# Banded attention and two MoE layers on one core: VectorE takes the reciprocal of step w+1 ahead of the bias and maximum of step w+2

**Trace summary.** How to read it: one execution, slowest core, us unless ns; L and a number is a source line. 1 busy time by engine, 2 the same in 40 slices (tenths; PEclk the granted TensorE clock), 3 DMA queues, 4 the chain that set the end, 5 groups by cost and what they waited for, 6 DMA issues and landing times.

```text
span 782.0 us, 11550 instructions
## 1 busy us (share of the span) xinstructions
PE 758.8 (97%) x4218; PEld 613.9 (79%) x4218; DVE 375.7 (48%) x851; ACT 324.1 (41%) x637; POOL 205.7 (26%) x267
## 2 busy tenths in 40 slices
PE   7999999999999999999999999999999999999994
PEld 5666557887878887788888887798898989898883
DVE  5777866542625235343245662545253455454331
ACT  5788864333242223341135541444242444443321
POOL 5478830000000400003200234332243422242421
PEclk9999999999999999999999999999999999999998
DMA  8768405400010000100333365446164374655221
GB/s 187 209 170 273 116 3 164 152 10 1 1 54 1 2 0 1 54 1 0 108 106 126 93 178 106 121 116 180 23 188 107 99 196 125 162 158 140 46 51 23
DMA packets 76380, 75.30 MB, mean 96 GB/s; under 512 B 46302, under 2 KB 53982, under 8 KB 76320
## 3 DMA queue, kind: packets, MB, share of 16 engines
q1 hardware_dynamic: 68272, 61.64, 26.6%
q0 software_dynamic: 7760, 12.89, 8.8%
q10 hardware_dynamic: 288, 0.00, 0.0%
HBM read 62.32 MB, written 13.75 MB: 97 GB/s over the span
## 4 chain that ended last, share of the span: by engine, by line
PE 87%; DVE 5%; DMA 2%; SPq 2%; issue 1%; ACT 1%; POOL 1%; DVEq 0%; ACTq 0%
PE banks L513 26%; PE banks L544 13%; PE banks L1047 11%; PE banks L1068 10%; PE banks L1110 8%; PE banks L1076 4%; PE banks L1089 4%; PE banks L1722 2%; PE banks L1702 2%; PE banks L1687 1%; SPq L1530 1%; PE banks L1037 1%; DMA rawv<-in_v_dram 1%; DMA rawk<-in_k_dram 1%; PE banks L1668 1%
## 5 line engine op out<-in xcount | busy, mean ns | idle before, releaser
L513 PE MATMUL banks<-XN,W_mid 128*128 128x512 f32 x552 | 134.5, 396 | 0.0
L513 PEld LDWEIGHTS banks<-XN,W_mid 128*128 128x128 f32 x552 | 103.5, 188 | 25.5 <-issue 1.0
L406 POOL DMA_INDIRECT slots<-entry,slot_x x24 | 23.9, 996 | 268.3 <-DVE slot_x L835 261.9
L1068 PE MATMUL banks<-W_mid,XN 128*128 128x512 f32 x240 | 72.2, 399 | 0.0
L513 PE MATMUL banks<-XN,W 128*128 128x512 f32 x288 | 70.5, 397 | 0.0
L513 PEld LDWEIGHTS banks<-XN,W 128*128 128x128 f32 x288 | 53.4, 188 | 14.4 <-issue 2.0
L650 ACT ACTIVATE HT<-act_b 128x512 fp32r<-128x512 f32 x36 | 22.8, 634 | 94.4 <-DVE act_b L756 86.3
L1110 PE MATMUL banks<-W_mid,XN 128*128 128x512 f32 x180 | 56.5, 406 | 0.0
L1606 POOL TENSOR_TENSOR prob<-prob,rinv 128x512 f32<-128x512 f32 (+1 forms) x47 | 47.5, 1010 | 32.5 <-DVE rinv L1909 32.3
L754 DVE TENSOR_TENSOR act_b<-act_b,banks 128x512 f32<-128x512 f32 x36 | 24.7, 686 | 64.5 <-ACT act_b L643 61.4
L934 POOL DMA_INDIRECT out_dram<-xT x16 | 25.5, 1596 | 102.0 <-DVE xT L1249 83.1
(11 more groups left out here) (228 smaller groups left out, 1417.6 us busy)
## 6 DMA issues: line engine op xcount, KB each, us to landing
stage<-in_moe_w_dram SPq DMA_DIRECT2D x64, 512.0 KB, 3.9
rawv<-in_v_dram SPq DMA_DIRECT2D x16, 192.0 KB, 3.3
out_dram<-zrow SPq DMA_DIRECT2D x1, 3072.0 KB, 12.8
moe_rows<-xT SPq DMA_DIRECT2D x12, 256.0 KB, 2.5
rawq<-in_q_dram SPq DMA_DIRECT2D x14, 192.0 KB, 3.2
rawk<-in_k_dram SPq DMA_DIRECT2D x14, 192.0 KB, 3.8
stage<-in_moe_w_gate_dram SPq DMA_DIRECT2D x4, 512.0 KB, 3.6
stage<-in_moe_w_val_dram SPq DMA_DIRECT2D x4, 512.0 KB, 3.8
```

Source lines behind the costliest of these rows:

```text
L513: last = nc.tensor.matmul(bank[2 * kind + n % 2][:], up_weight(kind, hw, k, c), xn[:, hx, k, :], start=(m == 0 and k == 0), stop=(m == 2 a ...
L1068: last = nc.tensor.matmul(bank[5 + t][:], he_pair[:, k, hh, t * P:(t + 1) * P], w2_part(e, hw, k), start=(q == 1), stop=(q == 24))
```

**Timings so far.**

- time, median of 3: 784.19 us (783.99 to 786.34)
- profiled execution: 783.9 us, span 782.0 us
- granted TensorE clock: 0.997
- busy over the span: PE 97%, PEld 79%, DVE 48%, ACT 41%, POOL 26%
- busy in 60 to 90 us (30 us): PE 27.36, DVE 23.45, ACT 24.58, POOL 24.09
- busy in 150 to 180 us (30 us): PE 30.00, DVE 13.53, ACT 10.04, POOL 0.00
- idle of TensorE's first matmul group of the turn, 18 to 110 us: PEld L1702 5.4, PE L1702 1.7

**Computes.**

```python
scores = scale * np.matmul(q, k.transpose(0, 1, 3, 2))      # B=2, H=8, S=768, D=64
keep = is_global | is_local                                 # 8 global keys, a local band of 96
scores = np.where(keep, scores + bias[None], -1000000000.0)
scores = scores - np.max(scores, axis=-1, keepdims=True)
a = np.exp(scores)
a = a / (np.sum(a, axis=-1, keepdims=True) + 1e-09)
attn = np.matmul(a, v)
x = attn.transpose(0, 2, 1, 3).reshape(B * S, H * D)        # 1536 x 512
...
x = moe(x)        # RMS norm, gated dense layer, 512 -> 1536 -> 512
out = moe2(x)     # top 2 of 8 experts, 512 -> 1024 -> 512
```

**Change tried.** In each round of VectorE's loop the two calls change places. `inverse(w + 1)` waits for the two exponentials of step w+1, then adds 1e-9 and takes the reciprocal; `bias_max(w + 2)` waits for the scores of step w+2. The work, the waits and the other engines' lists are the same.

```diff
                 for w in range(UB):
                     m, i = w // QT, w % QT
+                    if w + 1 < UB:
+                        inverse(w + 1)
                     if w + 2 < UB:
                         bias_max(w + 2)
-                    if w + 1 < UB:
-                        inverse(w + 1)
                     if w >= 1 and w - 1 not in COPY_ACT:
                         copy_turned(w - 1)
                     if w >= 5 and w % 4 == 1:
```

**Effect.** The kernel needs nearly the same time, 0.48% more.

| | before | after |
|---|---|---|
| time, median | 784.60 us (8 runs, 782.81 to 787.77) | 788.87 us (8 runs, 787.82 to 790.00) |
| ratio after to before, 95% interval | | 1.0048, 1.0032 to 1.0065 |
| profiled execution, span | 783.9 us, 782.0 us | 790.0 us, 788.1 us |
| busy over the span | PE 97%, DVE 48%, ACT 41%, POOL 26% | PE 97%, DVE 48%, ACT 41%, POOL 26% |

The kernel is 4.3 us slower. The profiled pair differs by more, 6.1 us. From the start of TensorE's last group of values products (L1722, at 115.13 us before and 121.27 us after) to the end of the span it takes 666.9 us before and 666.8 us after, so the difference lies in the attention. By the reciprocal of step 5 the profiled execution after is 3.0 us behind (20.0 us before, 23.0 us after), and from there to the last reciprocal it loses another 3.15 us (88.5 us, 91.6 us).

What follows compares the result with a forecast made beforehand. TensorE's own work was taken to bound most attention rounds, stretched by its waits. Late copies cost 6.6 us, earlier reciprocals return 2.4: about 4 us on 784.2, so 788.2 us, range 781 to 797.

Steps and rivals of the forecast that it cites:

- VectorE idles for the exponentials, and the maxima are about 0.9 us late: In the attention round shown, VectorE idles until about 51.40 us, does the reciprocal pair, and begins the maxima 0.88 us later.
- ScalarE loses little, since it started late anyway: In the round shown, ScalarE starts step w+2 only at 52.24 us; the delayed first maximum would end about 52.2.
- About half of the 33 copies pass 0.4 us on, 6.6 us: VectorE's 17 + 5 turned-probability copies and 11 output copies follow the maxima; about half delay TensorE 0.4 us, costing 6.6 us.
- Earlier reciprocals give back 2.4 us: In TensorE's 16 attention waits for GpSimd's product, earlier reciprocals give back 0.15 us each, 2.4 us.
- The sum: Over the attention rounds, 6.6 us lost by copies less 2.4 us given back: about 4 us slower, 788.2 us.
- The other side: Reciprocals fill VectorE's 16.9 us idle for scores; GpSimd gets them 0.8 us earlier, about 780.5 us; chance of faster 0.22.

**Why the prediction was right.**

The change made the kernel 4.3 us slower (784.60 to 788.87 us, ratio 1.0048, 1.0032 to 1.0065); the forecast was 4 us slower, 788.2 us.

**The main cause.** With the reciprocal of step w+1 first, VectorE stands still until the exponentials of w+1 end. The maxima of w+2 come behind that, and the copies out of PSUM (turned probabilities, attention output) behind the maxima. The copies end 0.32 us later against TensorE's turn (1.53 us instead of 1.22), and TensorE's matmuls wait 8.9 us for them instead of 2.8. The clearest run keeps the old order and puts a useless copy of 0.41 us ahead of these copies in 25 rounds. The copies were 0.20 us late and the maxima in time (ScalarE waited 4.8 us for them, 4.6 before); the kernel lost 2.8 us, and the matmul waits rose to 5.5. Two further runs agree. With the change (the swap of the two calls) made from step 6 on only in the 26 rounds in which VectorE has a copy the kernel lost 3.4 us (788.05 against 784.67); only in the 15 others, 0.4 us, with an interval that includes zero. In both of these the order also moved the maxima and the reciprocals. So late copies are shown to cost 2.8 us at two thirds of the swap's lateness; that they make all of the 4.3 us is not shown.

**VectorE idles for the exponentials, and the maxima are about 0.9 us late.** Right. VectorE waits 23.0 us for exponentials ahead of the reciprocal (1.2 before) and, from 18 us on, never for scores (16.9 before). The first maximum starts 1.71 us after its scores' matmuls began, 0.87 before: 0.84 us later.

**ScalarE loses little, since it started late anyway.** Partly. The one round that it was read from was near the average before (the exponential started 1.44 us after the maximum in it, 1.33 us on average), but not every round had that much room: ScalarE's waits for maxima went from 4.6 us to 9.8. What they cost is the open end. With the maxima later still by one copy (reciprocal, copies, maxima) these waits reached 24.7 us and the kernel 798.39 us, 13.7 us slower, so a chain of exponential, reciprocal, maximum and next exponential can set the time. With the copies ahead of the reciprocal and the maxima behind it, 2.25 us after the scores, no matmul waited for VectorE's copies and the kernel still took 788.25 us, 4.3 us more. That run does not settle the swap: its maxima were later than the swap's, and with the copies first and the old order behind them the kernel took 787.62 us, 3.6 us more, without any swap. Nor does a useless copy behind the copies out of PSUM, which cost 5.4 us (790.10 against 784.68) and made maxima, reciprocals and copies late together. How much of the swap's 4.3 us came by the chain stays open.

**About half of the 33 copies pass 0.4 us on, 6.6 us.** Right in size: the matmul waits for them rose by 6.1 us, with 17 matmul groups waiting where 8 did before. The waits that the forecast started from (5.7 us for one kind of copy) were those of the weight loads, which overlap with matmuls; those rose alike, by 6.2 us for both kinds. Two things were off. The lateness was 0.32 us on average, not the 0.6 us read from one round. And a small lateness may not be passed on in full: a useless copy of 0.27 us ahead of them made them 0.12 us late and cost 0.3 us, interval -0.6 to 1.6 (0.9992 to 1.0020 of 784.68), where in proportion to the swap it would be 1.6, at the edge of the interval.

**Earlier reciprocals give back 2.4 us.** The sign was right, the size was not. The reciprocals ended 0.45 us sooner after their exponentials (0.51 us instead of 0.96), where the round that was read gave 0.13. Weight loads waited 1.1 us for GpSimd's product instead of 4.9, but matmuls only 0.3 instead of 1.1. With the swap in the 15 rounds without copies, where this gain should have stood alone, none was measured (785.04 against 784.67). There TensorE's matmuls waited 0.5 us less for GpSimd's product and 1.4 us more for VectorE's copies. That a turn which starts earlier only brings TensorE sooner to its next wait would fit; no run shows it.

**The sum.** The direction and the path were foreseen. That 6.6 less 2.4 lands within 0.3 us of the 4.3 measured is in part luck, since both terms rest on one round whose lateness (0.6 us) and gain (0.13 us) were each far from the averages (0.32 and 0.45 us).

**The other side: the reciprocal moves into VectorE's idle time, 780.5 us.** It fell on its condition. The exponentials were mostly not done when the scores came: VectorE waited for them 29 times in the stage.

**What to carry to other kernels.**

When an in-order engine idles until an input arrives, moving another instruction into that gap pays only if its own input is there by then; compare the end of the one producer with the end of the other in several rounds. If it is not, all that stands behind it is late, and the price is read where the last of these results meets the limiting engine, here two instructions further on. A small delay may be taken up in part on the way: here copies that were 0.12 us late on average cost nothing measurable (0.3 us, interval -0.6 to 1.6), 0.20 us late 2.8 us, and 0.32 us late, with the two instructions exchanged, 4.3 us. So a run with a small dose that costs nothing does not clear a suspect; give it the full dose.

**What the runs showed of the hardware.**

A short VectorE instruction from SBUF to SBUF can be held until a running GpSimd instruction ends. The addition of 1e-9 to 128x2 sums takes 0.16 us in the median and up to 0.58 us. Before, in the timeline:

```profile
57.14 0.73 POOL L1597 TENSOR_TENSOR W<-early,W 128x256 fp32r<-128x256 f32 x1
...
57.34 0.56 DVE L1907 TENSOR_SCALAR rden<-rsum 128x2 f32<-128x2 f32 x1
```

GpSimd ends at 57.87 us, VectorE's addition at 57.90. In that trace 17 of the 48 additions start while a GpSimd instruction runs, and 14 of them end 0.01 to 0.03 us after it, however early they started; the 31 others take at most 0.17 us. Likewise the useless copy of 128x256, 0.27 us when it stood ahead of the copies out of PSUM, started during a GpSimd instruction in all of its 25 places behind them. There it took 0.75 us in the median and up to 1.03 us, and ended 0.14 to 0.16 us after that instruction.

The Trainium skill, in "SBUF — State Buffer", section "Who interferes with whom", says that a VectorE copy or tensor_scalar in a two-port mode and a GpSimd instruction exclude each other for a whole instruction, and that whoever issues first holds the ports. The traces agree for VectorE, the second to start. The other way round they agree only in direction: a copy of 0.41 us that started first and overlapped the product by 0.25 us (42.46 to 42.87 us, the product from 42.62) went with a product of 1.14 us instead of 1.04.

The fall of the start-up clock does not need the swap: the granted clock fell to about 0.50 for some microseconds between 12 and 22 us in the traces of all ten other kernels, six of them with the old order in steps 0 to 5, and not in that of the kernel before. Ahead of it TensorE had been idle for 0.67 to 1.35 us until a part of k arrived; in the kernel before for 0.47 us. The executions of the kernel before with a mean clock of 0.995 to 0.997 took 783.3 us in the median (8 runs beside the first group of experiments), those at 0.991 to 0.992 took 785.15 us (9 runs). A single profiled pair can therefore differ by some 2 us that no edit made.
